# Second attention: score products of two units side by side, both masks behind them

## What was changed

From unit 4 on, the step of an even unit issues the products of that unit, then those of the next unit, then the masks of the first and of the second; the step of the odd unit is empty on TensorE. The other engines keep their order. The first part of the diff moves the odd unit's turn on the shared bank 2 to the even unit's step.

```diff
--- before.py
+++ after.py
@@ -176,9 +176,11 @@
     if name == "out":
         _take(("out", b, at[0]), TURNS)
         ON["out", b, at[0]] = len(ON)
-    if name == "score" and 2 in BANKS[at[0]]:
-        SIDE[b, at[0]] = len(SIDE) + 1
-        _take(("score", b, at[0]), (2,))
+    if name == "score":
+        for x in [at[0]] if at[0] < 4 else [at[0], at[0] + 1] if at[0] % 2 == 0 else []:
+            if 2 in BANKS[x]:
+                SIDE[b, x] = len(SIDE) + 1
+                _take(("score", b, x), (2,))
 
 
 
@@ -1077,6 +1079,17 @@
 
             def score(b, x):
 
+                if x < 4:
+                    products(b, x)
+                    masked(b, x)
+                elif x % 2 == 0:
+                    products(b, x)
+                    products(b, x + 1)
+                    masked(b, x)
+                    masked(b, x + 1)
+
+            def products(b, x):
+
                 p, i = ORDER[x]
                 w = (i + 1) * P
                 hf = i // NT
@@ -1101,6 +1114,10 @@
                     part(1, w - 512, w)
                     pe.wait_ge(side_done, SIDE[b, x])
                     part(0, 512, w)
+
+            def masked(b, x):
+
+                w = (ORDER[x][1] + 1) * P
                 for e in range(2):
                     y = mm(scores_of(x, e)[:, w - P:w], identb[:, :], causal[:, :], start=False, stop=True)
                 y.then_inc(sc_full, 1)
```

## The program it belongs to

```python
B, S, D, E, Hd, K = 4, 768, 320, 4, 64, 2
for e in range(E):
    q, k, v = x @ wq[e], x @ wk[e], x @ wv[e]
    scores = scale * (q @ k.transpose(0, 2, 1))
    scores = np.where(causal, -1000000000.0, scores)   # causal: above the diagonal
    scores = scores - scores.max(-1, keepdims=True)
    a = np.exp(scores)
    a /= a.sum(-1, keepdims=True) + 1e-09
    ye = a @ v @ wo[e]
    for kk in range(K):
        mask = topk[:, :, kk] == e                     # the K best experts of a token
        out += mask[..., None] * w[:, :, kk:kk + 1] * ye
```

## Where the time went without the edit

| | before |
|---|---|
| time, median of 3 runs (lowest to highest) | 684.55 us (683.98 to 686.69) |
| time of the profiled execution | 682.67 us |
| its span | 680.8 us |
| TensorE (PE) busy | 603.7 us, 89% |
| VectorE (DVE) busy | 311.8 us, 46% |
| ScalarE (ACT) busy | 230.5 us, 34% |
| GpSimd (POOL) busy | 283.8 us, 42% |
| granted TensorE clock | 0.98 |
| share of the chain that ended last: PE, DVE, ACT | 73%, 13%, 6% |

### One profiled run, no edit

The page is one execution under the profiler, slowest core; times in us unless marked ns, Lnnn a source line. Parts: engine busy times, 40 slices in busy tenths (PEclk is TensorE's granted clock), DMA queues, the critical chain, the costliest instruction groups (busy, mean ns, idle before and its releaser), DMA issues.

```text
span 680.8 us, 16183 instructions
## 1 busy us (share of the span) xinstructions
PE 603.7 (89%) x6834; PEld 499.7 (73%) x6834; DVE 311.8 (46%) x735; ACT 230.5 (34%) x508; POOL 283.8 (42%) x383
## 2 busy tenths in 40 slices
PE   0668998999888998999988998999978997999898
PEld 0554677888766777888866777988866777998665
DVE  8552545564436335564336325564326323323451
ACT  2213355111336335111326336211326433123462
POOL 7343674342327334442227424442226424223380
PEclk9999898999989998999979999999989998999999
DMA  7293330233010010333010010330000010000001
GB/s 233 56 278 107 107 98 18 68 83 80 1 59 1 21 40 2 83 83 81 0 59 1 21 39 4 82 81 2 1 1 0 21 39 0 1 1 1 0 2 59
DMA packets 39303, 32.63 MB, mean 48 GB/s; under 512 B 28800, under 2 KB 35584, under 8 KB 39104
## 3 DMA queue, kind: packets, MB, share of 16 engines
q1 hardware_dynamic: 39232, 31.60, 16.4%
HBM read 27.07 MB, written 4.52 MB: 46 GB/s over the span
## 4 chain that ended last, share of the span: by engine, by line
PE 73%; DVE 13%; ACT 6%; issue 3%; DMA 2%; POOL 1%; SPq 1%; ACTq 0%; DVEq 0%
PE tb L944 32%; PE sA L944 25%; PE ob L944 8%; PE sB L944 5%; DVE nmax L877 5%; PE tb L1116 4%; ACT late L717 2%; DMA OT<-in_wout_t 1%; DVE X L784 1%; DVE bst L837 1%; DVE pt L789 1%; ACT pt L662 1%; POOL VK L560 1%; ACT RU L717 1%; ACT outb L724 1%
## 5 line engine op out<-in xcount | busy, mean ns | idle before, releaser
L944 PE MATMUL tb<-w_hi,VK 128*128 128x384 f32 x240 | 71.9, 359 | 5.4 <-POOL VK L560 5.4
L611 POOL TENSOR_SCALAR rr<-rs 128x2 f32<-128x2 f32 x48 | 10.7, 224 | 129.6 <-DVE wins L824 65.4
L944 PEld LDWEIGHTS tb<-w_hi,VK 128*128 128x128 f32 x240 | 45.7, 195 | 7.0 <-issue 5.9
L877 DVE TENSOR_REDUCE nmax<-sA 128x1 f32<-128x640 f32 (+3 forms) x48 | 32.0, 708 | 39.3 <-PE sA L944 39.3
L587 POOL TENSOR_TENSOR rstd<-ve,mhalf 128x1 f32<-128x1 f32 x24 | 13.3, 555 | 85.5 <-DVE ve L846 85.5
L837 DVE BATCH_NORM_STATS2 bst<-pt 128x6 f32<-128x512 f32 x24 | 16.7, 694 | 65.6 <-ACT pt L662 65.6
L944 PE MATMUL sA<-w_hi,VK 128*128 128x384 f32 x144 | 42.9, 356 | 0.8 <-issue 0.8
L944 PE MATMUL tb<-w_lo,VK 128*128 128x384 f32 x120 | 41.6, 347 | 0.0
L602 POOL TENSOR_TENSOR GQ<-RU,GQ 128x384 fp32r<-128x384 f32 x16 | 16.5, 1029 | 46.7 <-ACT GQ L690 46.7
L613 POOL TENSOR_TENSOR rr<-rr,mone 128x2 f32<-128x2 f32 x48 | 34.1, 710 | 4.0
L944 PE MATMUL tb<-wo_sb,OT 128*128 128x320 f32 x96 | 31.9, 456 | 3.4 <-DVE OT L887 1.9
(11 more groups left out here) (215 smaller groups left out, 1638.7 us busy)
## 6 DMA issues: line engine op xcount, KB each, us to landing
qkT<-in_qkT SPq DMA_DIRECT2D x48, 160.0 KB
KVN<-in_kvN SPq DMA_DIRECT2D x24, 320.0 KB, 4.5
Y<-in_oN SPq DMA_DIRECT2D x4, 960.0 KB, 5.1
stage<-in_weights SPq DMA_DIRECT2D x10, 384.0 KB, 6.6
out<-outb SPq DMA_DIRECT2D x24, 160.0 KB, 1.8
late<-in_wcat SPq DMA_DIRECT2D x1, 1158.0 KB, 7.5
RL<-rows_scratch SPq DMA_DIRECT2D x48, 12.0 KB
OT<-in_wout_t SPq DMA_DIRECT2D x1, 768.0 KB, 9.7
```

The lines of the kernel that those rows point to most:

```text
L877: V.tensor_reduce(nmax[:, n:n + 1], scores_of(x, e), AX.X, ALU.max, negate=True).then_inc(max_ready, 1)
L944: return nc.tensor.matmul(out, lhsT, rhs, start=start, stop=stop, **kw)
```

## On the chip

The edit cost 1.9% of the run time.

| | before | after |
|---|---|---|
| time, median | 685.62 us (683.98 to 686.97) | 696.92 us (695.93 to 697.05) |
| ratio, 95% interval | | 1.019 (1.015 to 1.023) |
| profiled execution, its span | 682.67, 680.8 us | 697.03, 695.0 us |
| PE busy, granted clock | 603.7 us, 0.980 | 600.6 us, 0.985 |
| chain that ended last: PE, DVE, ACT | 73%, 13%, 6% | 69%, 13%, 9% |

The prediction was 695 us, 685 to 704 us. In the changed kernel L946 is the matrix product (L944 before), L1133 the transposes (L1116), L719 the exponentials (L717), L884 and L709 the evictions on VectorE and ScalarE (L882 and L707).

The account below looks back on a forecast made before the run. TensorE's queue carries the end, held by the loop of scores, maxima and exponentials: 1.4 + 1.5 = 2.9 us a batch, 11.6 us over 4 batches, less some tenths for fewer drains, gives 695 us, range 685 to 704 us.

Parts of the forecast that it names:

- the loop between two pairs: Second attention, one pair's long products to the next's: 6.6 us in a row, 7.6 us with handoffs and one eviction.
- the row that was predicted: Between pairs: 1.7 us products and masks, 1.3 us short maxima, 1.8 us long maxima, two exponentials of 0.9 us.
- what stands behind the last pair: End of each batch on TensorE: 1.53 us of value products, done before the last long products, now follow them.
- the late mask: Short unit's mask behind the long unit's products: its maxima can't start early and queue on VectorE; no separate size.
- The way to the other side: Mask's weight load: 16 pairs each save 0.76 us idle, loop stays hidden; 12 us less, 672 us; chance of faster 0.13.

## Looking back

### Why the prediction was right, and where its sum was off

**The main cause.** The change takes the odd unit's products out from between the transposes and value products of earlier units. TensorE then has nothing to run while the other engines finish, and stands 4.6 us more in every batch: from the first product of unit 4 to the first value product of unit 6, called the stretch below, 28.5 instead of 23.8 us with 21.8 and 21.7 us of matmul work. By what ended the waits last, half is a wait for exponentials that the odd unit's products need (in the last batch 1.51 + 0.41 + 0.41 = 2.3 us, none before), and half are waits for evictions (4.4 us after, 2.1 us before). Over the whole span TensorE's waits of these two kinds grew by 18.5 us.

**Right: the loop between two pairs.** The prediction put products and masks, two maxima and two exponentials in a row, 7.6 us from one pair's long products to the next's. Measured they started at 648.21, 655.76, 663.48 and 671.33 us, so 7.6, 7.7 and 7.9 us apart. From there it had the last pair start 1.4 us later within its batch; it was 1.55 us. The first interval runs through the row that was predicted. The other two are as long partly by luck: the maxima on their chain are shorter, and longer evictions and a transpose stand there too (0.61, 0.42 and 0.43 us in the second).

**Too small: what stands behind the last pair.** The sum counted 1.53 us of value products that now follow the last pair instead of preceding it, and so 2.9 us a batch. With the measured 1.55 us this sum gives 3.1 us, and the loss a batch was 4.7 us. Left out were seven transposes that also ran before the last long products and now run behind them (0.50 us for three, 0.66 us for four), and a wait of 0.44 us for an eviction behind those: the other 1.6 us. So this term was mis-sized, at 1.5 us instead of 3.1 us. The prediction also named evictions only as queued on VectorE and gave TensorE no wait for them; but the other eviction waits of the changed kernel lie inside the three intervals between pairs, whose length it had nearly right.

**What hid that error.** 4 x 4.67 = 18.7 us, but the spans of the two profiled executions differ by 14.2 us. The work between the four stretches, which is the same in both kernels, took 3.7 us less after the change (131.9, 129.9 and 104.8 us before, 129.0, 128.3 and 105.6 us after), at mean clocks of 0.99, 1.00 and 0.97 instead of 0.96, 0.99 and 0.98. The first stretch also began 0.7 us earlier (198.86 instead of 199.60 us). 18.7 - 3.7 - 0.7 = 14.3 us. So it is partly luck that 695 us came so near to the 696.92 us measured.

**Partly right: the late mask.** The prediction gave the late start of the short unit's maxima as one reason. With the even unit's mask put back behind its own products, and the pairs kept, the kernel took 700.2 us against 683.8 us for the kernel before; the stretch took 27.7 us. The late mask is thus worth about 0.8 us of the 4.7 us.

**Neither the wait nor long maxima alone.** With only one wait added to the kernel before (behind the mask of each even unit from 4 on, for the exponentials that the next unit's products need), the stretch grew by 1.75 us at the full clock, and by 2.7 to 3.2 us in the three batches in which the clock fell behind that wait; with the change it grew by 4.7 us. That kernel took 697.0 us all the same, 3.5 us of it a later start of the first stretch. With maxima over 128 columns only, the wait for exponentials shrank from about 10 to 2.9 us, but the paired kernel stayed 14.7 us behind the unpaired one (683.6 and 668.9 us): with the score products gone from between them, the transposes and value products waited 13.6 us for evictions instead of 1.7 us. The stretches of these two were 3.7 us apart instead of 4.7 us: taking one wait away gives little of the time back. How much the evictions cost by themselves stays open, as no run takes their waits alone away.

**The way to the other side.** The rival was that 16 pairs each save 0.76 us in which the mask's weight load stands idle behind the products. That was not TensorE's own idle time: the products ran until 638.78 us and the mask started at 638.71 us, with no gap. A pair that waits for nothing does save something: products and masks of units 4 and 5 take 2.76 us together and 3.12 us apart. With this first pair alone the kernel took 688.4 us against 683.8 us (ratio 1.004, 0.999 to 1.008), and its stretch grew by 1.00 us, because one wait of 1.29 us a batch for an eviction, behind the later exponentials of unit 4, more than ate the 0.36 us.

**Why the queue matters.** A wait in front of the odd unit's products holds everything behind them: unit 6's mask, which needed nothing more, ran only after unit 7's products had waited 1.51 us, and with the mask in front it ran at once. The Trainium skill states the order that this rests on, on its page "TensorE: Matmul & The Clock Gate", section "The mechanism": matmuls start and end strictly in program order, while weight loads may be pulled ahead. The trace agrees on the order, with the mask at 657.04 us behind the products that started at 655.76 us.

### What to carry to other kernels

Before moving two pieces of work together, list what stood between them and what that work covered: here score products covered evictions and exponentials, and both waits came out, 2.3 us more of each a batch. Price a move by a stretch that holds the same work before and after, and count all work that changes sides of the last wait; the loop's length and the moved value products gave only two thirds of the loss. Compare the granted clock and the start too before a total is put down to the order.

### What the runs showed of the hardware that was not expected

The clock did not simply follow TensorE's idle time. In the changed kernel TensorE stood 6.7 us of each 28.5 us stretch, and all four ran at 1.00; with the one wait added to the kernel before it stood 3.0 to 3.4 us of a stretch, and three of four ran at 0.94 on the mean. Before, TensorE's clock fell to 0.50 (1.2 GHz) in the stretch from 265 to 268 us, after a few microseconds in which it was busy 0.3 to 0.8 of the time. In the changed kernel it stayed at 1.00 around nearly the same work, with the same 8.18 us of busy time in these ten microseconds. The window views of the kernel before and of the changed kernel:

```profile
260.00:270.00 10.00, 8.18 (x112) 0.83 0.02 4
```
```profile
260.00:270.00 10.00, 8.18 (x118) 1.00 0.02 4
```

The start also moves: the first scores of the second attention began at 161.7 to 169.2 us in kernels that do not differ up to there. That is one reason why totals scatter (the kernel before ran in 679.1 to 689.0 us over 19 runs), while stretches at the full clock hardly do: 23.84 us in all four batches before, 28.50 to 28.52 us after.
